# Attention and two MLPs: the first four tiles' scores from unsplit queries and keys

**Trace summary.** One profiled execution on the slowest core, in us unless ns is written; L12 is line 12 of the kernel. 1 busy time (PEld: TensorE's weight loads), 2 busy tenths in 40 slices (PEclk: granted clock), 3 DMA queues, 4 the chain that ended last, 5 costly groups with the idle time before them and its releaser, 6 DMA issues.

```text
span 623.0 us, 12869 instructions
## 1 busy us (share of the span) xinstructions
PE 612.2 (98%) x5146; PEld 553.5 (89%) x5146; DVE 433.8 (70%) x882; ACT 317.9 (51%) x594; POOL 236.1 (38%) x199
## 2 busy tenths in 40 slices
PE   8799999999999999999999999999999999999998
PEld 7667766776776789999999999999999999999997
DVE  4888788788788458634333343349999888888886
ACT  4777777787788625112011133347555544545542
POOL 4887868877878579400000036750000000000000
PEclk9999999999999999999999999999999999999999
DMA  5954525426312035300000003330000100001001
GB/s 152 296 142 133 149 76 168 111 86 192 83 43 103 4 133 188 118 2 1 1 1 0 1 35 122 116 119 18 34 1 2 51 1 2 1 1 52 1 1 52
DMA packets 19436, 43.44 MB, mean 70 GB/s; under 512 B 4144, under 2 KB 6704, under 8 KB 19376
## 3 DMA queue, kind: packets, MB, share of 16 engines
q1 hardware_dynamic: 19088, 42.18, 21.0%
q10 hardware_dynamic: 288, 0.43, 0.2%
HBM read 31.52 MB, written 2.36 MB: 54 GB/s over the span
## 4 chain that ended last, share of the span: by engine, by line
PE 94%; DVE 2%; DMA 1%; POOL 1%; issue 1%; SPq 0%; POOLq 0%
PE ps L858 33%; PE ps L896 32%; PE ps L831 12%; PE ps L793 10%; PE ps L813 6%; DVE prob L589 2%; PE ps L783 1%; DMA q_first<-in_q_dram 1%; DMA q_raw<-in_q_dram 1%; POOL q_sum L348 0%; DVE q_st L575 0%; POOL prob L384 0%; SPq L241 0%; POOL q_st L335 0%; POOL q_st L333 0%
## 5 line engine op out<-in xcount | busy, mean ns | idle before, releaser
L896 PE MATMUL ps<-g_hi,w_st 128*128 128x384 f32 x768 | 209.9, 335 | 0.0
L858 PE MATMUL ps<-x_hi,w_st 128*128 128x384 f32 x768 | 166.7, 339 | 0.0
L896 PEld LDWEIGHTS ps<-g_hi,w_st 128*128 128x128 f32 x768 | 140.1, 188 | 0.1
L858 PEld LDWEIGHTS ps<-x_hi,w_st 128*128 128x128 f32 x768 | 136.9, 188 | 0.6 <-issue 0.4
L896 PE MATMUL ps<-g_lo,w_st 128*128 128x384 f32 x384 | 128.5, 335 | 0.0
L390 POOL TENSOR_TENSOR w_st<-w_raw,w_st 128x512 fp32r<-128x512 f32 x56 | 78.8, 1434 | 129.4 <-ACT w_st L478 129.4
L589 DVE TENSOR_SCALAR_CACHE_REDUCE prob<-ps 128x1152 f32<-128x1152 f32 x72 | 97.7, 1357 | 30.2 <-PE ps L793 25.3
L384 POOL TENSOR_SCALAR prob<-prob,recip 128x1152 f32<-128x1152 f32 x72 | 88.9, 1235 | 33.9 <-DVE recip L607 33.4
L640 DVE TENSOR_TENSOR g_raw<-ps,g_raw 128x384 f32<-128x384 f32 x48 | 26.7, 556 | 102.8 <-ACT g_raw L502 102.8
L445 ACT ACTIVATE prob<-prob,negmax 128x1152 f32<-128x1152 f32 x72 | 90.8, 1261 | 7.8 <-DVE prob L589 4.2
L502 ACT ACTIVATE g_raw<-ps 128x384 f32<-128x384 f32 x48 | 23.4, 491 | 126.9 <-PE ps L858 126.9
(11 more groups left out here) (67 smaller groups left out, 610.6 us busy)
## 6 DMA issues: line engine op xcount, KB each, us to landing
w_raw<-in_w_dram SPq DMA_DIRECT2D x32, 512.0 KB, 3.4
q_st<-q_raw SPq DMA_DIRECT2D x28, 288.0 KB, 4.8
v_all<-in_v_dram SPq DMA_DIRECT2D x16, 288.0 KB, 3.2
q_raw<-in_q_dram SPq DMA_DIRECT2D x7, 576.0 KB, 3.6
k_odd<-in_k_dram SPq DMA_DIRECT2D x8, 288.0 KB, 4.1
out_dram<-y_out SPq DMA_DIRECT2D x12, 192.0 KB, 2.0
k_even<-in_k_dram SPq DMA_DIRECT2D x7, 288.0 KB, 4.1
q_tail<-q_sum SPq DMA_DIRECT2D x28, 16.0 KB, 2.9
```

What stands on the lines that cost most here:

```text
L858: last = pe.matmul(up_bank(u), w_slot(a, ft, kt * P, kt * P + P), (x_hi, x_lo)[b][:, kt, tokens(bk)], start=(kt == 0 and n == 0), stop=(kt ...
L896: last = pe.matmul(down_bank(dt), w_slot(a, ft, DM + dt * P, DM + dt * P + P), (g_hi, g_lo)[b][:, u % NG, :], start=(ft == 0 and n == 0), ...
```

**Starting point.**

| what | value |
|---|---|
| median of 3 runs | 625.3 us (625.01 to 627.62) |
| the profiled execution | 624.83 us, span 623.0 us |
| TensorE (PE) busy | 612.2 us, 98% |
| VectorE (DVE) busy | 433.8 us, 70% |
| ScalarE (ACT) busy | 317.9 us, 51% |
| GpSimd (POOL) busy | 236.1 us, 38% |
| share of the chain that ended last | PE 94%, DVE 2%, DMA 1%, POOL 1%, issue 1% |
| granted TensorE clock | 9 tenths or more in each of 40 slices |

**Task.**

```python
def _attn_ref(q, k, v):                      # q, k, v: (2, 8, 1152, 64) float32
    q_pool = q.reshape(B, H, S // 2, 2, D).mean(axis=3)
    scores = (1.0 / np.sqrt(D)) * np.matmul(q_pool, k.transpose(0, 1, 3, 2))
    scores = scores - np.max(scores, axis=-1, keepdims=True)
    attn = np.exp(scores)
    attn = attn / (np.sum(attn, axis=-1, keepdims=True) + 1e-09)
    return np.matmul(attn, v)

# then two MLPs on 1152 tokens, 512 -> 2048 -> 512
h = x @ w_in;  g = np.maximum(0.01 * h, h);                   x = g @ w_out
h = x @ w_in2; g = h * np.tanh(np.log1p(np.exp(h)));          y = g @ w_out2
```

**Modification.** The first four tiles' scores are made in fp32 straight from the summed queries and the raw keys, eight matmuls with 64-wide weights a tile, like the mixed tile. So only the second half of the first pair's queries is split, and the first pair's first head is loaded to `x_sum` in place of `q_raw`. `q_raw` is free from the start, and the second pair's queries are loaded as soon as the first head's first queries have landed. GpSimd splits them in one step, ahead of the low part of the first pair's second key, which moves to it from VectorE. The values of heads 2 and 3 and the first weights are loaded later. There are 22 warming products at the start where there were 36, and 2 behind each of tiles 1 to 3 where there were 3. Of the diff, unchanged lines are cut.

```diff
@@ -110,13 +111,12 @@
         w_in = [sem(f"w_in{j}") for j in range(NR)]
-        k_first_hi, k_first_lo = sem("k_first_hi"), sem("k_first_lo")
+        k_first_hi, k_first_lo = sem("k_first_hi"), [sem("k_first_lo0"), sem("k_first_lo1")]
 
...
         q1_sum = {at: sem("q1_sum%d%d" % at) for at in HG}
-        q1_hi = {at: sem("q1_hi%d%d" % at) for at in HG}
-        q1_lo = {at: sem("q1_lo%d%d" % at) for at in HG}
+        q1_hi, q1_lo = [[sem(f"q1_{part}{hh}") for hh in range(2)] for part in ("hi", "lo")]
         k_split, q_split = sem("k_split"), sem("q_split")
@@ -206,14 +206,14 @@
 
-            return (q_raw, q_first)[hh]
+            return (x_sum, q_first)[hh]
 
...
 
-        def first_st(part, hh, g):
-            c = hh * NQ + g * 2 * P
+        def first_st(part, hh):
+            c = hh * NQ + 2 * P
             return q_st[:, 0, part, c:c + 2 * P]
@@ -257,14 +257,15 @@
                     sp.wait_ge(scores_ready, PT * (n - 2) + MIXED + 1)
+                if n == 2:
+                    for hh in range(2):
+                        sp.wait_ge(k_first_lo[hh], 1)
                 for hh in range(2):
...
                 if n == 1:
-                    for g in range(2):
-                        sp.wait_ge(q1_lo[0, g], 1)
-                    sp.wait_ge(q_first_tail, 1)
+                    first_in(sp, 0, 0)
                 else:
@@ -286,13 +287,17 @@
             load_k(1)
-            for head in range(4):
+            for head in range(2):
                 load_v(head)
-            for u in range(NR):
-                sp.dma_start(w_raw[:, u, :], w[u]).then_inc(w_in[u], 16)
             for n in range(NPAIR):
...
                     move_q(n + 1)
+                if n == 0:
+                    for head in range(2, 4):
+                        load_v(head)
+                if n == 1:
+                    for u in range(NR):
+                        sp.dma_start(w_raw[:, u, :], w[u]).then_inc(w_in[u], 16)
                 if n + 2 < NPAIR:
@@ -324,16 +329,24 @@
 
-            def first_pair(hh, g):
-
+            def first_sum(hh, g):
                 raw, c = first_raw(hh), GROUP_Q[g]
...
                 pool.tensor_tensor(raw[:, 0, c], raw[:, 0, c], raw[:, 1, c], ALU.add).then_inc(q1_sum[hh, g], 1)
-                pool.wait_ge(q1_sum[hh, g], 1)
-                pool.tensor_scalar(first_st(0, hh, g), raw[:, 0, c], 1.0, 1.0, ALU.mult, ALU.mult).then_inc(q1_hi[hh, g], 1)
-                pool.wait_ge(q1_hi[hh, g], 1)
-                pool.tensor_tensor(first_st(1, hh, g), raw[:, 0, c], first_st(0, hh, g).bitcast(F32), ALU.subtract)\
-                    .then_inc(q1_lo[hh, g], 1)
+
+            def first_parts(hh):
+
+                raw, c = first_raw(hh), GROUP_Q[1]
+                pool.wait_ge(q1_sum[hh, 1], 1)
+                pool.tensor_scalar(first_st(0, hh), raw[:, 0, c], 1.0, 1.0, ALU.mult, ALU.mult).then_inc(q1_hi[hh], 1)
+                pool.wait_ge(q1_hi[hh], 1)
+                pool.tensor_tensor(first_st(1, hh), raw[:, 0, c], first_st(0, hh).bitcast(F32), ALU.subtract)\
+                    .then_inc(q1_lo[hh], 1)
+
+            def first_k_lo(hh):
+                pool.wait_ge(k_first_hi, hh + 1)
+                pool.tensor_tensor(k_st[:, 0, hh, 1, :], k_raw[0][:, hh, :], k_st[:, 0, hh, 0, :].bitcast(F32), ALU.subtract)\
+                    .then_inc(k_first_lo[hh], 1)
 
@@ -360,7 +373,8 @@
                 if n == 1:
-                    pool.wait_ge(k_first_lo, 2)
+                    for j in range(2):
+                        pool.wait_ge(k_first_lo[j], 1)
                 if n >= 2:
@@ -390,30 +404,35 @@
 
-            first_pair(1, 0)
-            first_pair(0, 1)
+            FIRST_TURNS = {2: (0,), 3: (1, 2), 5: (3,), 6: (4,), 7: (5,), 8: (6,)}
+            first_sum(1, 0)
+            first_sum(0, 1)
             first_tail(0)
             first_tail(1)
+            first_parts(0)
             for step in range(TILES + 2):
...
                     normalise(step - 2)
+                if n == 0 and t == 4:
+                    first_k_lo(1)
                 if n + 1 < NPAIR:
-                    turn = t - 2 if n == 0 else t
-                    if turn == 0:
-                        sum_q(n + 1)
-                    if turn == 1:
-                        hi_of_q(n + 1)
-                    if turn == 2:
-                        lo_of_q(n + 1)
-                    if turn == 3:
-                        hi_of_k(n + 1, 0)
-                    if turn == 4:
-                        lo_of_k(n + 1, 0)
-                    if turn == 5:
-                        hi_of_k(n + 1, 1)
-                    if turn == 6:
-                        lo_of_k(n + 1, 1)
+
+                    for turn in FIRST_TURNS.get(t, ()) if n == 0 else (t,):
+                        if turn == 0:
+                            sum_q(n + 1)
+                        if turn == 1:
+                            hi_of_q(n + 1)
+                        if turn == 2:
+                            lo_of_q(n + 1)
+                        if turn == 3:
+                            hi_of_k(n + 1, 0)
+                        if turn == 4:
+                            lo_of_k(n + 1, 0)
+                        if turn == 5:
+                            hi_of_k(n + 1, 1)
+                        if turn == 6:
+                            lo_of_k(n + 1, 1)
                 if n == NPAIR - 1 and t < 2 * FIRST_W:
@@ -428,16 +447,16 @@
             act.dma_start(k_raw[0][:, 0, :], k[0, 0]).then_inc(k_in[0], 16)
-            act.dma_start(q_raw[D:P, :, LOAD_Q[0]], q[0, 0:D, :, LOAD_Q[0]]).then_inc(q1_in[0, 0, 1], 16)
+            act.dma_start(first_raw(0)[D:P, :, LOAD_Q[0]], q[0, 0:D, :, LOAD_Q[0]]).then_inc(q1_in[0, 0, 1], 16)
             act.preload_act_table_set("natural_log_exp_and_others")
...
 
-            def first_q_hi(hh, g):
-                act.wait_ge(q1_sum[hh, g], 1)
-                act.copy(first_st(0, hh, g), first_raw(hh)[:, 0, GROUP_Q[g]]).then_inc(q1_hi[hh, g], 1)
+            def first_q_hi(hh):
+                act.wait_ge(q1_sum[hh, 1], 1)
+                act.copy(first_st(0, hh), first_raw(hh)[:, 0, GROUP_Q[1]]).then_inc(q1_hi[hh], 1)
 
@@ -461,8 +480,7 @@
                 if u < FIRST_W:
-                    for g in range(2):
-                        act.wait_ge(q1_lo[1, g], 1)
+                    act.wait_ge(q1_lo[1], 1)
                     act.wait_ge(q_first_tail, 2)
@@ -477,13 +495,12 @@
 
-            first_q_hi(0, 0)
             first_k_hi(0)
...
                 if step == 6:
-                    first_q_hi(1, 1)
+                    first_q_hi(1)
                 if 0 <= step - LATE < TILES:
@@ -570,15 +587,15 @@
 
-            def first_q_lo(hh, g):
-                dve.wait_ge(q1_hi[hh, g], 1)
-                dve.tensor_tensor(first_st(1, hh, g), first_raw(hh)[:, 0, GROUP_Q[g]], first_st(0, hh, g).bitcast(F32),
-                                  ALU.subtract).then_inc(q1_lo[hh, g], 1)
+            def first_q_lo(hh):
+                dve.wait_ge(q1_hi[hh], 1)
+                dve.tensor_tensor(first_st(1, hh), first_raw(hh)[:, 0, GROUP_Q[1]], first_st(0, hh).bitcast(F32),
+                                  ALU.subtract).then_inc(q1_lo[hh], 1)
 
...
                 dve.tensor_tensor(k_st[:, 0, hh, 1, :], k_raw[0][:, hh, :], k_st[:, 0, hh, 0, :].bitcast(F32), ALU.subtract)\
-                    .then_inc(k_first_lo, 1)
+                    .then_inc(k_first_lo[hh], 1)
 
@@ -614,9 +631,7 @@
             first_q_sum(0, 0)
-            first_q_lo(0, 0)
             first_k_lo(0)
-            first_k_lo(1)
             for step in range(STEPS):
@@ -626,7 +641,7 @@
                 if step == 6:
-                    first_q_lo(1, 1)
+                    first_q_lo(1)
                 if step < TILES:
@@ -734,7 +749,7 @@
 
-            for _ in range(36):
+            for _ in range(22):
                 pe.transpose(ps[:, 7, 0:P], ident[:, :], ident[:, :])
@@ -748,22 +763,20 @@
                 n, t = divmod(tile, PT)
-                if t == 0:
-                    if n == 0:
-                        pe.wait_ge(k_first_lo, 1)
-                        pe.wait_ge(q1_lo[0, 0], 1)
-                    else:
-                        pe.wait_ge(k_split, 4 * n - 2)
-                        for j in range(4):
-                            pe.wait_ge(q_moved[j], 16 * n)
-                if t == 2:
-                    if n == 0:
-                        pe.wait_ge(k_first_lo, 2)
-                        pe.wait_ge(q1_lo[1, 0], 1)
-                    else:
-                        pe.wait_ge(k_split, 4 * n)
-                if n == 0 and t in (5, 7):
-                    pe.wait_ge(q1_lo[PLACE[t][1], 1], 1)
+                if t == 0 and n > 0:
+                    pe.wait_ge(k_split, 4 * n - 2)
+                    for j in range(4):
+                        pe.wait_ge(q_moved[j], 16 * n)
+                if t == 2 and n > 0:
+                    pe.wait_ge(k_split, 4 * n)
```

(21 more changed lines are left out.)

**Estimate beforehand.** TensorE (98% busy) was taken to bound the kernel, its opening waiting on VectorE, ScalarE and GpSimd. Tile 0's 2.1 us and the rest overlap to 2.8 us: 625.3 - 2.8 = 622.5 us, range 620.8 to 624.6.

**After the run.** New time over old: 0.9961, so close to no change.

The changed kernel takes 622.77 us (median of 12) where the kernel before takes 625.22 us beside it. The ratio is 0.9961, 95% interval 0.9952 to 0.9969: 2.45 us by the medians.

What follows compares the result with a forecast made beforehand.

Steps and rivals of the forecast that it cites:

- the first term: At the head: tile 0's scores no longer wait for the split key and start 2.1 us earlier.
- the second: Load of the second pair's queries issued near 6.3 us instead of 12.63, adding 0.7 us to the 2.1.
- With no split on the path tile 0 starts near 6.75, so 2.1 us earlier.: At the head: summed queries are there at 6.67 us, so tile 0 starts near 6.75 instead of 8.83.
- Tiles 1 to 3: In the opening: perhaps 0.2 us faster each, but VectorE becomes their pace and takes most of that back.
- Tile 1's transposes ... come at about 16.2.: After the early load they wait only for tile 0's transposes, near 15, plus warming; 19.05 us before.
- The second gain, by the early load, of some 0.7 us.: Early load frees tile 1's transposes; tile 5's scores near 17.6, 2.8 us earlier, overlapping the 2.1.
- VectorE's crowded step ... stays as long.: VectorE's work before tile 7's scores was to take as long as in the kernel before.
- inside its slack: After tile 5's scores GpSimd takes one more key split, claimed to fit in its idle time.
- The other side, a fallen clock.: Opening: less warming drops the clock, half-speed products until about 17 us add 4 us, 626.5 us; slower had chance 0.07.

**Why the prediction was right in total and wrong in some of its parts.**

**The total.** 622.5 us was forecast, range 620.8 to 624.6; measured were 622.77, and 623.17 on another chip, 2.0 to 2.5 us below the kernel before. The change that was forecast was 2.8 us: 2.1 by the earlier start of tile 0 and 0.7 by the earlier load. The total came near because the first term held; the second was several times too large at its place, and the range was wide enough to cover that.

**The main cause.** The opening had two chains side by side. One is the first pair's split, behind which tile 0's scores started. The other is the load of the second pair's queries, issued at 12.63 us, behind which GpSimd's sum and then tile 1's normalisation stood. The change shortens both: in the traces tile 0's scores lead by 1.71 us, tile 0's transposes by 1.75, tile 1's transposes and the end by 1.90. Neither chain alone gives that. With fp32 scores and shorter warming but the load where it had been, and the old order of splits, the kernel took 625.86 us against 625.21 for the kernel before: TensorE reached tile 1's transposes early and waited 2.37 us for the normalisation behind the load, and the clock fell to its lower level (granted 0.50) behind that pause, which cost about 1.5 us more. With the load alone put back in the changed kernel it was 624.97 against 625.46, by waits of 0.45 and 1.01 us. The early load alone gave 624.18 against 625.46 (0.7 us by the ratio of 0.9989). With the shorter warming between tiles beside it, and split scores still, 623.71 against 625.21, most of the gain. All of it together gave 623.17 on that chip. So the early load is the condition for the gain; the first chain can then be shortened by fp32 scores or, nearly as well, by less warming between split tiles. Shorter warming without the early load in a kernel with split scores, the new order of splits and the later loads of values and weights were not tried by themselves.

**"With no split on the path tile 0 starts near 6.75, so 2.1 us earlier."** The mechanism held: from the first sum to the first scores 0.57 us instead of 2.58. The clock time was 7.12, since the queries landed 0.3 us later in that execution. As a source of the gain it was oversized: beside load and warming the fp32 form is worth 0.54 us (623.17 against 623.71), within the noise. Side by side, tile 0 started 1.80 us sooner behind the first sum with fp32 scores (0.85 us against 2.65); 0.45 of that went on the way from tile 0 to its transposes (7.95 against 7.50 us) and 0.74 in VectorE's step before tile 7 (4.29 against 3.55), which leaves 0.61.

**Tiles 1 to 3.** They were forecast to win up to 0.2 us each, most of it taken back, by an fp32 tile that costs 0.14 us more and a warming product less that saves 0.31. The product less saved 0.23 (0.94 to 0.71), as the row has a part of some 0.25 us (0.94 - 3 x 0.23) that doesn't shrink with their number. That the three tiles would win almost nothing was right (7.94 us to the transposes, 7.98 before), but VectorE was named as the reason. The tiles are 1.78 us apart, 1.14 of it fp32 matmuls (9.89 to 11.03) and 0.64 warming (11.03 to 11.67), one behind the other on TensorE. With the old warming put back they were 1.99 us apart, with split scores and the shorter warming 1.63, so it was TensorE that set the pace. What the shorter warming saves, the fp32 form mostly spends.

**"Tile 1's transposes ... come at about 16.2."** They were to wait only for tile 0's transposes and warming once the load was early. This step failed. They came at 17.15. Tile 0's transposes have to be copied out of PSUM first, and VectorE's half of the copy stands behind a row maximum that begins at 15.09, and is done at 17.05. Before the change the same copy ended at 18.80 us, 0.25 us ahead of the start at 19.05: at this place the load cost no more than that, and with nothing but the early load the distance to tile 0's transposes shrank only from 2.24 to 2.08 us. The idle time's row named only the wait that ended last. So tile 5's scores were 1.90 us earlier and not 2.8. With the copy put ahead of the row maximum, tile 1's transposes and the scores of tiles 5 and 6 came 0.38 us sooner and the time stayed (0.9964 against 0.9961): VectorE's next sum of queries, begun sooner under GpSimd's normalisation, took 1.20 us instead of 0.87 and ended with it as before.

**The second gain, by the early load, of some 0.7 us.** It was held for an addition to the 2.1 us of tile 0's earlier start and was the condition for it. Alone it is worth about that much (0.9989, 0.7 us), but by another way: 0.16 us at tile 1's transposes and 0.64 before tile 7's scores, where the step took 3.56 us instead of 4.20. Also missed: the third pair's load waits until the second pair's split queries have left `q_raw`. With the load late it was issued at 29.20 us, landed at 35.28, and TensorE waited another 1.01 us at 38.02.

**"VectorE's crowded step ... stays as long."** True of the change (4.16 us from tile 6's to tile 7's scores, 4.20 before), but not a constant: 3.55 us with the early load and split scores, where GpSimd did not run over VectorE's sum of queries. This is where a part of the possible gain stayed. The forecast also had GpSimd take the split of the key's low part "inside its slack". There was none at this place: in the trace of the changed kernel GpSimd works from 11.74 to 25.02 us with no gap above 0.1 us, that split (18.86, 1.43 us) stands just ahead of the normalisation under which VectorE's sum runs, and with split scores and the key's low part left to VectorE GpSimd was idle for 0.86 us there. That the moved split is what costs this was not tried by itself.

**The other side, a fallen clock.** It did not happen in either trace of the changed kernel, whose pause ahead of tile 0 is 0.65 us or less: the 22 products ended at 6.47 us and not near 5.5, as they took 4.95 us where a share of the 36 products' 6.47 us gives 3.95. In 2 of 12 and 4 of 11 executions its clock is recorded at 0.997, with times 1.3 and 0.9 us longer in the median; the kernel before has that in 10 of 23 beside the latter. It was real in the neighbourhood: with 22 products and split scores TensorE paused 2.77 us, two tiles' scores took 3.25 us instead of 1.86, and single executions reached 627.8 us, though eight of twelve stayed at 624.0 or less. So the 22 products and the early start go together. What the shorter warming brings: with the 36 and 3 products put back the changed kernel took 624.01 us, 0.9975 of the kernel before, where the change has 0.9961 and 0.9968: 0.4 to 0.9 us of the gain, by ratios whose intervals touch.

**What to carry to other kernels.**

Where an engine's idle time ends in one named wait, ask what the next wait behind it would have been: here it was 0.25 us away at one place, and in return a chain that looked secondary took back all that was won on the first. So try each part of a change without the others before giving it a share; with the part that looked largest and the shorter warming, but the load late, the kernel was no faster. And give work back in the same measure as the pause it fills: with 22 warming products at the start and nothing that starts sooner behind them, four of twelve executions took 625.2 us or more.

**What the runs showed of the hardware.**

- The first loads land at a time that differs between executions. VectorE's first sum of queries, the first use of them, started at 4.82, 5.04, 5.17, 5.21, 5.30, 5.59, 6.25, 6.26, 6.55, 6.59 and 6.67 us in eleven traces whose first loads are issued at the same times. That spread of 1.85 us is nearly the whole gain, so single spans (620.2 to 624.3 us) can rank such kernels wrongly, and distances from the first sum do better.
- The same 36 warming products took 5.76, 6.42, 6.45, 6.47 and 7.11 us, so a fixed number of them ended anywhere between 7.28 and 8.64 us and itself held tile 0 back when the queries were early. What sets the length was not tried. The Trainium skill, "TensorE: Matmul & The Clock Gate", section "What's actually happening", says that TensorE starts throttled, is released by activity, and that how many matmuls run slow at the start differs from run to run; the spread of the warming times agrees.
- VectorE's sum of 128x256 queries, both inputs in SBUF, took 0.42 us in six traces, in which GpSimd was idle at its start or its running instruction ended at most 0.15 us into it. In five others, where a GpSimd instruction begun before it ran on for 0.60, 0.64, 0.73, 0.92 and 0.93 us, it took 0.87, 0.92, 1.00, 1.20 and 1.20 us: each time the rest of GpSimd's instruction and 0.27 or 0.28 us. So beginning it sooner under that instruction brought nothing.
- The granted clock was recorded as 1.00 in a stretch in which 24 score matmuls took 3.25 us instead of 1.86, and as 0.50 in another kernel's stretch behind a similar pause.
